# Attention score levels in pairs, in the two halves of the score banks

**Trace summary.** How to read it: one execution, slowest core, us unless ns; L and a number is a source line. 1 busy time by engine, 2 the same in 40 slices (tenths; PEclk the granted TensorE clock), 3 DMA queues, 4 the chain that set the end, 5 groups by cost and what they waited for, 6 DMA issues and landing times. The chain is left out here.

```text
span 1793.4 us, 49258 instructions
## 1 busy us (share of the span) xinstructions
PE 1585.9 (88%) x20400; PEld 1511.4 (84%) x20400; DVE 1365.9 (76%) x2495; ACT 709.4 (40%) x1450; POOL 266.6 (15%) x287
## 2 busy tenths in 40 slices
PE   0334589889999999999999999999999999999999
PEld 0323488879998999999898999999898999999999
DVE  7889987878877977977977977977977977842221
ACT  1343354353443444343344344444344444332232
POOL 3443332222101101101110110110110110100000
PEclk9997599999999999999999999999999999999999
DMA  3666599887775876677675786676775776668866
GB/s 71 203 210 209 168 354 338 260 289 258 225 203 168 239 229 209 188 224 209 207 235 158 223 245 197 197 217 201 215 226 181 208 233 191 194 193 245 254 213 214
DMA packets 154717, 390.19 MB, mean 218 GB/s; under 512 B 17024, under 2 KB 47744, under 8 KB 152192
## 3 DMA queue, kind: packets, MB, share of 16 engines
q1 hardware_dynamic: 154496, 387.04, 70.8%
HBM read 344.51 MB, written 42.47 MB: 216 GB/s over the span
## 5 line engine op out<-in xcount | busy, mean ns | idle before, releaser
L931 PE MATMUL ops<-wb,hid 128*128 128x384 f32 x3456 | 672.5, 341 | 11.4 <-DVE acc L744 6.7
L931 PEld LDWEIGHTS ops<-wb,hid 128*128 128x128 f32 x3456 | 597.1, 189 | 24.5 <-issue 14.7
L917 PE MATMUL hps<-xt,wa 128*128 128x384 f32 x2304 | 448.7, 338 | 7.3 <-DMA wa<-split 4.4
L917 PEld LDWEIGHTS hps<-xt,wa 128*128 128x128 f32 x2304 | 405.4, 190 | 10.3 <-DMA wa<-split 4.8
L793 DVE TENSOR_TENSOR hid<-act_t,hid 128x384 fp32r<-128x384 f32 x384 | 216.7, 564 | 238.3 <-ACT act_t L505 165.4
L821 PEld LDWEIGHTS sc<-qx,K 64*64 64x64 f32 x10752 | 190.9, 146 | 172.1 <-issue 164.1
L821 PE MATMUL sc<-qx,K 64*64 64x64 f32 x10752 | 214.2, 233 | 130.3 <-DVE A L664 53.8
L505 ACT ACTIVATE hid<-hps 128x384 fp32r<-128x384 f32 x256 | 125.6, 491 | 463.2 <-PE hps L917 463.1
L917 PE MATMUL hps<-x2t,wa 128*128 128x384 f32 x1152 | 218.6, 336 | 12.0 <-issue 12.0
L917 PEld LDWEIGHTS hps<-x2t,wa 128*128 128x128 f32 x1152 | 200.4, 188 | 14.7 <-issue 14.3
L664 DVE COPY_PREDICATED A<-masks,sc 128x512 f32<-128x512 int32 x168 | 149.4, 889 | 59.7 <-PE sc L821 59.7
(11 more groups left out here) (81 smaller groups left out, 1325.9 us busy)
## 6 DMA issues: line engine op xcount, KB each, us to landing
wa<-split SPq DMA_DIRECT2D x384, 384.0 KB, 3.9
wb<-split SPq DMA_DIRECT2D x384, 384.0 KB, 3.8
split<-w_split SPq DMA_DIRECT2D x48, 768.0 KB, 5.4
ins<-heads_in SPq DMA_DIRECT2D x48, 384.0 KB, 8.0
w_raw<-w SPq DMA_DIRECT2D x64, 192.0 KB, 5.1
vd<-values SPq DMA_DIRECT2D x24, 192.0 KB, 4.4
out<-acc SPq DMA_DIRECT2D x8, 576.0 KB, 3.4
w_raw<-w_in SPq DMA_DIRECT2D x16, 192.0 KB, 5.9
```

The costliest lines, as they stand in the source:

```text
L917: mm = pe.matmul(hps[:, j % 2, 0:TB], w[:, a, k], x[:, c, k], start=(k + a + c == 0), stop=(k == KT_ - 1 and a == 1))
L931: mm = pe.matmul(ops[:, t, 0:DM], hid[:, j % RH, a, t * C:(t + 1) * C], wb[:, j % RB, c], start=first and a + c == 0, stop=last and a == 1)
```

**Old kernel.**

| what | us |
|---|---|
| time, median of 3 runs (1793.07 to 1795.57) | 1795.56 |
| profiled execution: its own time | 1795.08 |
| profiled execution: span | 1793.4 |
| busy TensorE (PE) / VectorE (DVE) / ScalarE (ACT) | 1585.9 / 1365.9 / 709.4 |
| PE / DVE busy in the 40 us from 100 to 140 (attention alone) | 11.73 / 35.45 |
| PE / DVE busy in the 66 us from 700 to 766 (both) | 64.89 / 54.91 |
| PE waits after 190 us: transpose of y (L875) for the merge m0 (L660), 16 times | 12.6 |
| PE waits after 190 us: transpose of K (L836) for the merge m7 (L664), twice | 2.8 |
| DVE waits before 190 us: merge (L664) for score matmuls (L821), 3 times | 3.5 |

**Task.**

```python
B, H, S, D = 4, 8, 768, 48
scale = np.minimum(mag, 0.999) / (mag + 1e-06)      # mag = |a|
for t in range(S):
    S_re, S_im = ar*S_re - ai*S_im + kv, ar*S_im + ai*S_re   # kv = outer(k_t, v_t)
    y[:, :, t] = einsum('bhd,bhde->bhe', q[:, :, t], S_re)
x = y as (3072, 384)
for e in range(4):  out += p[:, e:e+1] * (np.maximum(x @ w1[e], 0) @ w2[e])   # 384 -> 1024 -> 384
h = out @ w_in;  result = np.maximum(0.01*h, h) @ w_out                       # 384 -> 2048 -> 384
```

**Patch.** Two levels now go to TensorE in one slot: s1 with s2, s3 with s4, s5 with s6, and s7 alone (slots 0, 3, 6, 9). Odd levels write the second 64 of every 128 columns of `sc`, even levels the first 64. An even level no longer waits for the merge of the odd one before it; a merge of an odd level waits until both levels of its pair are done. The lists of ScalarE and VectorE are put in another order: the Q product of a level stands in a later slot than the ScalarE copy that it waits for, and the block of small products "+d6" to "+d2" of the next chunk, which came after m7, now comes ahead of it.

```diff
-PE_AT = {0: ["s1"], 3: ["s2"], 4: ["s3"], 6: ["s4"], 7: ["s5"], 9: ["s6"], 10: ["s7"],
+PE_AT = {0: ["s1", "s2"], 3: ["s3", "s4"], 6: ["s5", "s6"], 9: ["s7"],
          11: ["t"], 12: ["z"], 14: ["x"]}
-ACT_AT = {0: ["k1"], 1: ["n1"], 2: ["x3", "n2"], 4: ["k2", "x4"], 5: ["k3", "x5", "n3"], 6: ["x6", "n4"], 7: ["k4"],
-          8: ["x7", "k5"], 10: ["k6"], 11: ["t"], 12: ["c"], 13: ["+x1"], 14: ["y", "s", "+k0"], 15: ["+x2"]}
-DVE_AT = {0: ["q1"], 1: ["k1", "m1"], 2: ["+n1"], 3: ["q2", "m2", "+n2"],
-          4: ["k2", "q3", "+n3"], 5: ["m3", "k3", "q4", "+n4"], 6: ["m4", "+n5"],
-          7: ["k4", "q5", "m5", "+n6"], 8: ["k5", "q6", "+n7", "+u0", "+u1"], 9: ["m6", "+u2", "+u3", "+u4", "+u5"],
-          10: ["k6", "m7", "+d6", "+d5", "+d4", "+d3", "+d2"], 11: ["+d1", "+d0"],
+ACT_AT = {0: ["n1"], 1: ["x3", "k1"], 2: ["n2", "k2", "x4"], 4: ["x5", "k3"], 5: ["n3", "k4", "x6"],
+          6: ["n4"], 7: ["x7", "k5"], 8: ["k6"], 11: ["t"], 12: ["c"], 13: ["+x1"], 14: ["y", "s", "+k0"], 15: ["+x2"]}
+DVE_AT = {0: ["q1"], 1: ["k1", "m1", "+n1"], 2: ["q2", "k2", "m2"], 3: ["q3", "+n2"],
+          4: ["k3", "m3", "+n3", "+n4"], 5: ["q4", "k4", "m4"], 6: ["q5", "+n5", "+n6"],
+          7: ["k5", "m5", "+u0"], 8: ["q6", "k6", "m6", "+n7", "+u1"], 9: ["+u2", "+u3", "+u4", "+u5", "+d6", "+d5", "+d4", "+d3", "+d2"],
+          10: ["m7", "+d1"], 11: ["+d0"],
           12: ["+w"], 13: ["+m0", "s"], 14: ["+q0", "+k0", "y"]}
...
-                dve.wait_ge(sc_done, n * 8 + s + 1)
+                dve.wait_ge(sc_done, n * 8 + (min(s + 1 + s % 2, 8) if s else 1))
...
-                    sc[:].rearrange("p g (a w) -> p (g a) w", w=C)[:, :, 0:C // 2]
+                    sc[:].rearrange("p g (a w) -> p (g a) w", w=C)[:, :, s % 2 * C // 2:s % 2 * C // 2 + C // 2]
...
-                pe.wait_ge(masked, n * 8 + s)
+                if s % 2:
+                    pe.wait_ge(masked, n * 8 + s)
...
-                                mm = pe.matmul(sc[o, hf, a * C:a * C + C // 2],
+                                mm = pe.matmul(sc[o, hf, a * C + s % 2 * C // 2:a * C + s % 2 * C // 2 + C // 2],
```

**Effect.** The change took the kernel from 1794.48 us to 1856.28 us (medians of 4 runs each), 62 us slower where 1783 us was predicted.

A forecast was written before the change was run, and what follows sets the result against it. TensorE was taken to set the pace with an MLP block (21 chunks), VectorE with attention alone. The terms -12.6 - 8 + 17 - 9 gave about -13 us, so 1783 us, range 1767 to 1804.

The forecast's parts named there:

- 30 us gained by the rest of the change: Whole kernel: 12.6 us from changes of shape, 8 us from the transpose of y, 9 us with attention alone.
- the wait for m7: Slot 11 with an MLP: TensorE's transpose of K waits for m7 behind d6 to d2, about 0.8 us a chunk, 17 us.
- the head start: Second half of the chunk: VectorE starts it some 2.8 us earlier, set against 3.8 us of d6 to d2.
- Three changes of shape fewer in each chunk: TensorE, 21 chunks with an MLP: three levels directly follow another, each saving 0.20 us, 12.6 us gone.
- The wait of the transpose of y for m0: With an MLP: VectorE comes to m0 earlier, so 8 of 12.6 us of this TensorE wait go.
- Attention alone: Stretch without MLP: Q products' 9.0 us of waits for ScalarE copies go almost whole, some merge waits too; 9 us net.
- The prediction's way to slower: VectorE late in slots 9 and 10: m7 holds the transpose of K 2.6 us a chunk, 55 us, 1821 us; slower 0.21.

**Why the prediction was wrong.**

The main cause of the outcome is one reordering inside the change: on VectorE the small products d6 to d2 of the next chunk now stand ahead of m7, the last merge of the current chunk, and TensorE's transpose of K waits for m7. With m7 put ahead of them again and all else of the change kept, the kernel took 1797.12 instead of 1856.28 us; with that reordering alone in the kernel before, it took 1879.75 instead of 1792.68 us.

The forecast was 1783 us: 17 us lost by this reordering, 30 us gained by the rest of the change. The runs give about 59 us lost by the reordering (1856.28 - 1797.12) and, for the rest, not a gain but some 4 us more (1797.12 against 1792.68 us).

The prediction named the wait for m7, with the 3.8 us that d6 to d2 take, and sized it at 0.8 us a chunk, 17 us. It was 43.0 us, 2.0 us a chunk. The step that failed is the head start that was set against the 3.8 us: "VectorE starts the second half of the chunk some 2.8 us earlier". Its sum does not follow from its own terms either: 3.8 - 2.8 us, plus the 0.6 us by which TensorE was to come earlier, less the 0.3 us from the end of m7 to the transpose before, is 1.3 us a chunk and 27 us.

In the second chunk of a block that half starts with the combine of the experts' outputs (L748). It waits for an `mlp_out` of slot 3, and this matmul group now stands behind the pair s3 and s4, where before s3 and s4 came after it. So TensorE released VectorE later in its own list and had less left to do before the transpose. The lines of before: first TensorE (the start of the chunk's slot 0, the transpose), then VectorE (the combine, m7).

```profile
703.74 1.73 PE L917 MATMUL hps<-xt,wa 128*128 128x384 f32 x9
...
749.07 1.04 PE L836 MATMUL sc<-ident,K 128*128 128x128 f32 x8
```

```profile
721.38 1.65 DVE L748 SCALAR_TENSOR_TENSOR acc<-ops,p_nrm,acc 128x384 f32<-128x384 f32 x3
...
748.05 0.73 DVE L664 COPY_PREDICATED A<-masks,sc 128x512 f32<-128x512 int32 x1
```

From the combine to the transpose TensorE took 749.07 - 721.38 = 27.69 us, and VectorE reached the end of m7 in 748.78 - 721.38 = 27.40 us: in time by 0.3 us. The same chunk in the kernel after (the second TensorE line is the last group ahead of the transpose):

```profile
729.58 1.73 PE L918 MATMUL hps<-xt,wa 128*128 128x384 f32 x9
...
772.46 1.73 PE L918 MATMUL hps<-xt,wa 128*128 128x384 f32 x9
776.57 1.55 PE L837 MATMUL sc<-ident,K 128*128 128x128 f32 x8 [2.38 <-DVE A L664]
```

```profile
746.73 1.67 DVE L748 SCALAR_TENSOR_TENSOR acc<-ops,p_nrm,acc 128x384 f32<-128x384 f32 x3 [0.80 <-PE ops L932]
...
775.79 0.72 DVE L664 COPY_PREDICATED A<-masks,sc 128x512 f32<-128x512 int32 x1
```

TensorE is ready for the transpose at 772.46 + 1.73 = 774.19 us, 27.46 us after the combine, and VectorE is through m7 at 776.51 us, 29.78 us after it. The missing 2.3 us are the wait. Counted from the start of slot 0, the combine starts after 17.15 us where it started after 17.64: 0.5 us earlier. What follows it up to the end of m7 grew by 2.4 us and not by 3.8, since k2 and q3 now stand ahead of it: 1.4 us. So the head start was 1.9 us and not 2.8, and TensorE came 0.7 us earlier.

The seven second chunks hold 19.0 of the 43.0 us. In the first chunks (9.0 us) VectorE copies rows of the block before at that place, without a wait. In one of them, counted from the chunk's first score matmul, m7 starts 0.8 us later than before (43.49 against 42.65 us), close to the 1.0 us of the sum, but TensorE is there 1.5 us earlier (42.39 against 43.86 us) where the sum had 0.6; the three pairs, at 0.37 us each, are 1.1 us of that. In the third chunks (15.0 us) both engines come later than before, and by which steps was not worked out.

The sum also had no term for the clock. Between the whole change and the change with m7 put first, the stretch of 21 chunks differs by 59.7 us: 33.7 us of TensorE's idle time and 26.0 us of its busy time, with 57.5 us of half clock between them, which would add half as much to the busy time. The Trainium skill (TensorE: Matmul & The Clock Gate, Part 1) says that idleness throttles TensorE's clock and activity releases it; these traces agree, with nine matmuls in 3.04 us, where 1.8 us is usual, behind the idle time of 2.38 us above. Whether the clock costs time of its own stays open: with idle transposes filling the wait the half clock fell from 108.1 to 51.2 us, and the kernel took 1858.66 us all the same.

The other terms, one by one:

- Three changes of shape fewer in each chunk, 12.6 us: right in kind and too small. A pair takes 2.23 us instead of 2.60 us, which is 0.37 x 3 x 21 = 23 us. With m7 put first, TensorE's busy time in the stretch was 14.7 us lower than before, though it ran 30 us longer at half clock.
- That gain did not reach the time. From one transpose of y to the next, with m7 put first, the first and second chunks of the blocks after the first took a median of 63.8 us (65.9 before), 21.6 us less over all of them; the third took 68.2 to 74.8 us (66.6 to 67.9 before; the last chunk of all 66.4 and 65.0), 24.9 us more. In the third chunk of a block the slots after the expert stage have no `mlp_out`, and the pair s3 and s4 comes before VectorE has merged m2: some 2.1 us of waiting, which the sum did not have (22.6 us over all pairs in the change). With the ScalarE copies x4 and x6 moved forward as well the kernel took 1794.08 us, no less than before: the pair waits for m2.
- Three of those third chunks hold 20.5 of the 24.9 us. In each of the three TensorE also stops inside the pair, for 3.3 to 4.2 us, with no releaser in the trace; before, no third chunk had such a stop. During each stop a 16 KB transfer of the instruction queue (q8) lands, and the matmuls go on 1.3 to 1.6 us later. That this transfer is the cause was not tested.
- The wait of the transpose of y for m0, 8 us: it went, 9.4 us.
- Attention alone, 9 us: nothing came. The first MLP matmul started 1.9 us later. VectorE's waits for the copies did fall, from 9.0 to 5.4 us, but its busy time in that stretch rose from 191.3 to 195.8 us: other products than before ran beside GpSimd's work. The four of L552, for one, took 7.6 us instead of 3.6 us; three of them now ran wholly beside a GpSimd product, 2.3 us each.

The prediction's way to slower was this very mechanism, with 2.6 us a chunk and 1821 us; it had 0.21, and it should have had the larger part. Its 55 us of loss are near the 59 us measured; it still came out 35 us short, because the 30 us of gains that it counted did not come.

**What to carry to other kernels.**

Before work is moved ahead of an instruction that another engine waits for, measure both sides from the same event: how long the waiting engine takes from there to its wait, and how long the working engine takes from there to the end of that instruction. Here, in the second chunk of a block, it was 27.69 against 27.40 us, a slack of 0.3 us, and 3.8 us were put into it. An event that releases the working engine can itself move in the other engine's list, so an earlier start has to be counted against the waiter's position and not against the clock on the wall.

**What the runs showed of the hardware.**

TensorE's granted clock went to half behind single idle times of 1.9 to 5.1 us in the stretch of 21 chunks of the kernel after, though not behind each: after nine idle times of 1.5 to 2.4 us there it stayed. Behind one of 2.38 us nine matmuls took 3.04 us where 1.8 us is usual. Runs with more idle time of TensorE in the stretch had more half clock, not in proportion: 20.8, 50.6, 88.7 and 108.1 us of half clock with 54.7, 70.4, 107.6 and 104.1 us idle in the kernel before, the change with m7 first, the kernel before with d6 to d2 first, and the change.

A VectorE product of two tensors in SBUF became up to 3.4 times as long while GpSimd worked. In the kernel after, the same form with GpSimd idle, and then during the two GpSimd products from 100.58 to 104.62 us:

```profile
97.55 0.68 DVE L648 TENSOR_TENSOR K<-K,T 128x512 f32<-128x512 f32 x1
...
102.87 2.30 DVE L648 TENSOR_TENSOR K<-K,T 128x512 f32<-128x512 f32 x1
```

```profile
100.58 4.04 POOL L383 TENSOR_TENSOR w_split<-w_raw,w_split 128x768 fp32r<-128x768 f32 x2 [17.00 <-ACT w_split L514]
```

The Trainium skill (SBUF — State Buffer, "Who interferes with whom") says that a VectorE instruction with two SBUF inputs contends with a GpSimd instruction that reads SBUF. The trace agrees: 0.68 us alone, 2.30 us beside it.
